# Attention, mixture of experts and ELU layer on one core: GpSimd instead of SyncE issues the transfers that place the attended global rows

## Chip, cores and metric

The kernel runs on one core of a Trainium2 chip. The metric is device time in microseconds (us) of one execution. The core's engines are TensorE (PE; its weight loads are PEld), VectorE (DVE), ScalarE (ACT), GpSimd (POOL) and SyncE (SP). SyncE, ScalarE and GpSimd each issue transfers (DMAs) from a queue of their own (SPq, ACTq, POOLq), and 16 DMA engines carry them out.

## What is computed

All arrays are float32. Three layers follow one another:

```python
# 1. local and global attention: batch 4, 8 heads, 512 local rows, 32 global rows, head_dim 64
k_all, v_all = concat(k_g, k_l), concat(v_g, v_l)
out_g = softmax(q_g @ k_all.T / 8) @ v_all                      # global rows see every key
s_l = concat(q_l @ k_g.T / 8, where(|i - j| <= 32, q_l @ k_l.T / 8, -1e9))
out_l = softmax(s_l) @ v_all                                    # local rows: global keys and a window
x = concat(out_g, out_l)  ->  (4 * 544 = 2176 rows, 8 * 64 = 512 columns)
# 2. mixture of 8 experts, each row to its best one
e = argmax(x @ w_gate); gate = softmax(x @ w_gate)[e]; eom = sigmoid(x @ w_output_gate)[e]
x = gate * eom * (relu(x @ w1[e]) @ w2[e])                      # 512 -> 1024 -> 512
# 3. last layer
h = x @ w_in; g = where(h > 0, h, exp(min(h, 0)) - 1); return g @ w_out   # 512 -> 2048 -> 512
```

## The kernel before

The program is written out by engine: each engine has its own instruction stream, and semaphores (`wait_ge`, `then_inc`) order them. A transfer adds 16 to its semaphore when it has landed.

**Attention.** The 32 pairs of batch and head are taken as 16 pairs of heads, two of them to a duo j (`DUOS` = 8), and each duo has five steps r. Steps 0, 1 (first pair) and 3, 4 (second pair) are local rows; step 2 (`GLOBAL`) is the duo's global rows. Scores of step r are made by TensorE while the probabilities of step r - 2 are transposed (`attn_P`, L1325 and L1334) and the output of step r - 3 is made (`attn_O`, L1354, L1359, L1370). GpSimd packs the probabilities of the global keys of each local step into `PX` (`pack_px`, L604), which L1334 transposes, and loads the V rows of the global keys of the next duo in steps 0 and 1 (`load_vg`, L546 and L548, five transfers). VectorE scales each output and writes it: local rows to the tiles `X` (L930), global rows to `XS` (L935), which holds them by head. Each such write adds 1 to s_X, so a batch, which is two duos, is complete at s_X = 10 (b + 1), and its last global rows are there two earlier.

**The seam.** The experts want x by whole rows. `place_global(b)` (L449 to L453) moves the global rows of batch b from `XS` into the last of the 17 x tiles, by four transfers of 16 KB within the on-chip memory, each of 32 partitions by 2 by 64 elements; each adds 16 to s_xg. `store_x(b)` (L444 to L447) stores the 512 local rows of batch b, 1 MB, to the scratch tensor `x_rows` in HBM, and `store_globals` (L455 to L458) two batches' global rows. SyncE does all of these in one order, after its last attention load: `store_x` and `place_global` for b = 0, 1, 2, with `store_globals(0, 2)` behind b = 1; then `place_global(3)`; then, with s_O and s_X at 40, `store_x(3)` and `store_globals(2, 4)`; then the weights of expert 1 (L474, L478), once the first gather has landed, and the later weights (L442).

Routing starts in the last duo: TensorE transposes each x tile (`route_T`, L1411), multiplies four tiles' transposes by the gate weights (`route_L`, L1428), and brings the logits back to rows (`route_back`, L1436); ScalarE and VectorE copy between these. The last group holds the last tile alone, so `route_T(16)` waits for s_xg at 256, that is for all 16 placements. Meanwhile the first two slots of expert 0 are filled early: VectorE works out their rows (L1012 to L1019), and GpSimd gathers these from `x_rows` (L640), for which the first two batches' stores must have landed (s_xe). TensorE transposes the gathered rows (`slot_T`, L1489), and `slot_H` (L1507) and `slot_Y` (L1530) are an expert's two products. Within `slot_H(0)` it makes the counts from which VectorE sorts all rows by expert. Some 20 slots of 128 rows follow, and then the last layer (L1608, L1618), in chunks of 3 and 4 tiles.

**GpSimd's order** is: constants, `pack_px` of duo 0, a loop of the sequencer over duos 1 to 7 with four `pack_px` and two `load_vg` each, then the early gathers, the later gathers (L625) with the stores of the slots' results (L632), and at the end the scatter of the output rows (L659).

Of the kernel before, what the change touches and what calls it, by code (L numbers as in the profile page):

```python
# [17 lines left out]
def local_global_attention_moe_elu(nc, q_l, k_l, v_l, q_g, k_g, v_g,  # L18
                                   w_gate, w_output_gate, w1, w2, w_in, w_out, out):
    B, H, SL, D = q_l.shape  # L20
    SG = q_g.shape[2]
# [10 lines left out]
    DUOS = PAIRS // 2  # L32
    STEPS = 5
    LAST = STEPS * DUOS
    B_STEPS = STEPS * H // 4
# [11 lines left out]
    TT = N // P  # L47
# [23 lines left out]
    def place(at, name, shape, dt):  # L71
        n = 2 if dt == BF16 else 4
        for d in shape[1:]:
            n *= d
        return nc.alloc_sbuf_tensor_at(name, shape, dt, offset=at), at + -(-n // 32) * 32
# [8 lines left out]
    X, at = place(at, "x_tiles", [P, TT, DM], F32)  # L84
# [52 lines left out]
    XS, at = place(hT_at, "x_global_by_head", [P, DUOS, D], F32)  # L137
# [128 lines left out]
    with ctx:  # L266
# [14 lines left out]
        def sem(name):  # L281
            return ctx.enter_context(nc.semaphore(name))
# [15 lines left out]
        s_O, s_re, s_ri, s_X = sem("attended"), sem("sum_eps"), sem("sum_inverse"), sem("x_written")  # L298
        s_xg = sem("x_global_moved")
# [69 lines left out]
        def _(sp):  # L369
# [74 lines left out]
            def store_x(b):  # L444
                sp.wait_ge(s_X, B_STEPS * (b + 1))
                sp.dma_start(x_rows[b * (SG + SL) + SG:(b + 1) * (SG + SL), :].rearrange("(t p) c -> p t c", p=P),
                             X[:, b * QT:(b + 1) * QT, :]).then_inc(s_xe if b < EARLY else s_xst, 16)  # L447

            def place_global(b):  # L449
                sp.wait_ge(s_X, B_STEPS * (b + 1) - 2)  # L450
                columns = X[SG * b:SG * b + SG, TT - 1, :].rearrange("p (j g d) -> p j g d", j=2, d=D)
                for g in range(4):
                    sp.dma_start(columns[:, :, g, :], XS[g * SG:(g + 1) * SG, 2 * b:2 * b + 2, :]).then_inc(s_xg, 16)  # L453

            def store_globals(b0, b1, stored):  # L455
                sp.wait_ge(s_xg, 16 * 4 * b1)
                sp.dma_start(x_rows.rearrange("(b r) c -> b r c", b=B)[b0:b1, 0:SG, :],
                             X[SG * b0:SG * b1, TT - 1, :]).then_inc(stored, 16)  # L458

            for b in range(B - 1):  # L460
                store_x(b)
                place_global(b)
                if b == EARLY - 1:
                    store_globals(0, EARLY, s_xe)

            sp.wait_ge(s_yst, 16 * YPAD)
            place_global(B - 1)
            sp.wait_ge(s_O, LAST)
            sp.wait_ge(s_X, LAST)
            store_x(B - 1)  # L470
# [25 lines left out]
            for n in range(PIECES):  # L496
                r, c = divmod(n if n < HALF else SECOND[n - HALF], F2 // PC)
# [21 lines left out]
        def _(pool):  # L519
# [21 lines left out]
            def load_vg(j, z, first=False):  # L541
                i = 2 * j + z
                two = bass.ds(2 * i, 2)
                if not first:
                    pool.wait_ge(s_O, STEPS * j if z else STEPS * j - 2)
                pool.dma_start(VW[0:SG, z, 0, :, 0, :], vg_p[:, two, :]).then_inc(s_vg[z], 16)  # L546
                for n in range(QT):
                    pool.dma_start(VG[n * SG:(n + 1) * SG, z, n, :],  # L548
                                   vg_p[:, bass.ds(2 * i + n % 2, 1), :].rearrange("s o d -> s (o d)")
                                   ).then_inc(s_vg[z], 16)  # L550

            pool.wait_ge(s_vz, 1)
            for z in range(2):
                load_vg(0, z, first=True)
# [43 lines left out]
            def pack_px(j, r, first=False):  # L598
                c, n = PX_OF[r], STEPS * j + r
                pool.wait_ge(s_exp, n + 1)  # L600
                if not first:
                    pool.wait_ge(s_P2, n - (2 if r < 2 else 3) + 1)
                pool.sem_inc(s_pxgo, 1)
                nc.gpsimd.tensor_copy(PX[:, c, :, :], SM[SM_OF[r]][:, :, 0:SG]).then_inc(s_px, 1)  # L604

            pool.wait_ge(s_rc, 10 + B)
            for r in (0, 1, 3, 4):
                pack_px(0, r, first=r < 2)
            with pool.Fori(1, DUOS) as j:
                for r in (0, 1, 3, 4):  # L610
                    pack_px(j, r)
                    if r < 2:
                        load_vg(j, r)

            def load_x(s):

                pool.wait_ge(s_row, s + 1)
                if not isinstance(s, int):
                    pool.wait_ge(s_Tx, s)

                    pool.wait_ge(s_pm, s - 2)
                    nc.gpsimd.tensor_tensor(pmark[:, 1:2], pmark[:, 0:1], pmark[:, 0:1], ALU.add).then_inc(s_pm, 1)
                elif s > 0:
                    pool.wait_ge(s_Tx, s)
                pool.indirect_dma_start(xrow[:, :], None, x_rows[:, :],  # L625
                                        bass.IndirectOffsetOnAxis(ap=rowbuf[:, :], axis=0)).then_inc(s_xrow, 16)
# [1044 lines left out]
```

## Time and profile before

| | |
|---|---|
| time, 3 runs | 842.28 us median (842.16 to 843.89) |
| the profiled execution | 840.24 us, span 838.5 us |
| busy share of the span | PE 95%, PEld 77%, DVE 51%, ACT 49%, POOL 14% |
| chain that ended last | PE 85%, ACT 4%, DVE 3%, issue 3%, POOL 2%, SPq 1%, DMA 1% |
| TensorE's granted clock, mean | 0.988 |
| transfers | 87.68 MB, mean 105 GB/s |
| SyncE's queue | 68.15 MB; GpSimd's 17.31 MB; ScalarE's 1.62 MB |

The busy shares say that TensorE is nearly always at work. The chain that ended last is the list of what the end waited for, followed back from the last instruction; a stretch of it in which TensorE does not stand is a stretch in which the kernel waited for another engine or for a transfer. Durations are those of one profiled execution. The granted clock is a share of TensorE's full clock, averaged over a stretch.

### The profile page before, as it was taken

The page shows a single profiled execution, that of the slowest core. Times are in us where ns is not written, and L with a number is a line of the kernel's source. Part 1 is how long each engine was busy: PE and PEld are TensorE (multiplying, and loading weights), DVE is VectorE, ACT ScalarE, POOL GpSimd, SP SyncE. Part 2 cuts the span into 40 slices and gives each one's busy share as a digit, 9 for nine tenths or more (in the row PEclk, how much of TensorE's full clock was granted, in tenths as well). Part 3 has the DMA queues.
Part 4 walks back from the last instruction along what each step waited for, and adds up shares of the span by engine and source line. Part 5 has one row for each costly group of instructions (what it writes and reads, how often), then busy time and mean ns, then how long its engine had stood idle before and what let it go on. Part 6 is the DMA issues. An engine that isn't in the chain of part 4 may idle for free.

```text
span 838.5 us, 17382 instructions
## 1 busy us (share of the span) xinstructions
PE 792.7 (95%) x5117; PEld 648.2 (77%) x5118; DVE 431.8 (51%) x1137; ACT 406.7 (49%) x942; POOL 115.1 (14%) x232
## 2 busy tenths in 40 slices
PE   4999999888999999999999999999999899999994
PEld 3676776566888888878878898888899788889994
DVE  2667678477574563575276653334344343443441
ACT  5889998234253453574165444333334343334332
POOL 8233443001111111101100001000100100001001
PEclk9999999999999999999999999999999999999998
DMA  9677674571171671786155011001101100011001
GB/s 189 169 172 180 160 171 140 197 284 51 39 250 57 218 250 60 255 269 214 41 184 168 26 39 39 1 13 39 50 1 39 52 1 1 26 26 51 0 26 38
DMA packets 106976, 87.68 MB, mean 105 GB/s; under 512 B 76532, under 2 KB 77812, under 8 KB 106932
## 3 DMA queue, kind: packets, MB, share of 16 engines
q1 hardware_dynamic: 95492, 68.15, 28.1%
q0 software_dynamic: 7600, 17.31, 6.1%
q10 hardware_dynamic: 3840, 1.62, 0.9%
q8 instruction: 28, 0.46, 0.2%
q14 instruction: 16, 0.13, 0.1%
HBM read 71.59 MB, written 15.20 MB: 104 GB/s over the span
## 4 chain that ended last, share of the span: by engine, by line
PE 85%; ACT 4%; issue 3%; DVE 3%; POOL 2%; SPq 1%; DMA 1%; ACTq 1%; POOLq 0%; DVEq 0%
PE ps L1618 23%; PE ps L1608 22%; PE ps L1507 12%; PE ps L1530 12%; PE ps L1519 2%; PE ps L1325 2%; PE ps L1359 2%; PE ps L1282 2%; PE ps L1305 2%; PE ps L1354 1%; PE ps L1587 1%; PE ps L1489 1%; ACT scores L695 1%; SPq L453 1%; ACT weights_hi L705 1%
## 5 line engine op out<-in xcount | busy, mean ns | idle before, releaser
L851 ACT ACTIVATE h_relu<-ps 128x384 f32<-128x384 f32 (+1 forms) x80 | 42.7, 534 | 168.5 <-DVE h_min L1254 164.4
L1608 PE MATMUL ps<-x2T_hi,weights_hi 128*128 128x384 f32 (+1 forms) x320 | 115.0, 359 | 3.4 <-issue 2.6
L1608 PE MATMUL ps<-x2T_hi,weights_lo 128*128 128x384 f32 (+1 forms) x320 | 114.5, 358 | 0.0
L1608 PE MATMUL ps<-x2T_lo,weights_hi 128*128 128x384 f32 (+1 forms) x320 | 114.2, 357 | 0.0
L1618 PE MATMUL ps<-weights_hi,elu_hi 128*128 128x512 f32 x272 | 108.1, 398 | 0.6 <-DVE weights_lo L940 0.6
L1618 PE MATMUL ps<-weights_lo,elu_hi 128*128 128x512 f32 x272 | 107.6, 395 | 0.0
L1618 PE MATMUL ps<-weights_hi,elu_lo 128*128 128x512 f32 x272 | 107.2, 394 | 0.0
L1258 DVE SCALAR_TENSOR_TENSOR h_relu<-h_min,h_relu 128x384 f32<-128x384 f32 (+1 forms) x80 | 48.9, 612 | 90.7 <-ACT h_min L852 90.7
L1254 DVE TENSOR_SCALAR h_min<-ps 128x384 f32<-128x384 f32 (+1 forms) x80 | 48.7, 608 | 77.2 <-PE ps L1608 77.2
L1261 DVE TENSOR_TENSOR elu_lo<-h_relu,elu_hi 128x384 fp32r<-128x384 f32 (+1 forms) x80 | 48.9, 612 | 50.9 <-ACT elu_hi L854 50.9
L854 ACT ACTIVATE elu_hi<-h_relu 128x384 fp32r<-128x384 f32 (+1 forms) x80 | 45.6, 570 | 54.2 <-DVE h_relu L1258 54.2
L1608 PEld LDWEIGHTS ps<-x2T_hi,weights_hi 128*128 128x128 f32 x320 | 60.1, 188 | 11.8 <-issue 4.0
L659 POOL DMA_INDIRECT out_rows_all<-out_rows,out_rows_numbers x17 | 16.6, 976 | 373.0 <-ACT out_rows L868 370.3
L1608 PEld LDWEIGHTS ps<-x2T_lo,weights_hi 128*128 128x128 f32 x320 | 60.1, 188 | 8.3 <-issue 1.6
L1530 PE MATMUL ps<-weights_hi,hT_hi 128*128 (+1 forms) x160 | 64.9, 406 | 0.2 <-DVE hT_lo L988 0.2
L1608 PEld LDWEIGHTS ps<-x2T_hi,weights_lo 128*128 128x128 f32 x320 | 60.1, 188 | 5.0
L1530 PE MATMUL ps<-weights_hi,hT_lo 128*128 (+1 forms) x160 | 63.2, 395 | 0.0
L1530 PE MATMUL ps<-weights_lo,hT_hi 128*128 (+1 forms) x160 | 63.2, 395 | 0.0
L1618 PEld LDWEIGHTS ps<-weights_hi,elu_hi 128*128 128x128 f32 x272 | 51.1, 188 | 11.5 <-issue 0.9
L1618 PEld LDWEIGHTS ps<-weights_hi,elu_lo 128*128 128x128 f32 x272 | 51.0, 188 | 10.9
L1618 PEld LDWEIGHTS ps<-weights_lo,elu_hi 128*128 128x128 f32 x272 | 51.1, 188 | 9.8
L1507 PE MATMUL ps<-weights_hi,xT_hi 128*128 (+1 forms) x160 | 53.5, 416 | 3.9 <-DVE weights_lo L940 1.8
(259 smaller groups left out, 1449.6 us busy)
## 6 DMA issues: line engine op xcount, KB each, us to landing
stage_a<-in_moe_w SPq DMA_DIRECT2D x64, 256.0 KB, 3.9
stage_b<-in_moe_w SPq DMA_DIRECT2D x48, 256.0 KB, 5.1
y_sorted<-y_row POOLq DMA_DIRECT2D x20, 256.0 KB, 2.5
x_rows<-x_tiles SPq DMA_DIRECT2D x4, 1024.0 KB
expert_raw<-in_moe_w SPq DMA_DIRECT2D x4, 1024.0 KB, 11.6
q_rows<-in_q_l SPq DMA_DIRECT2D x30, 128.0 KB, 3.1
v_windows<-in_v_l SPq DMA_DIRECT2D x15, 256.0 KB, 3.1
k_rows<-in_k_l SPq DMA_DIRECT2D x28, 128.0 KB, 3.0
```

Source lines behind the costliest of these rows:

```text
L851: act.activation(rl[:, f % 2, 0:w], bank(U_B[f % 2], w), ACT.Relu).then_inc(s_rl, 1)
L854: act.activation(gh[:, f % 4, 0:w], rl[:, f % 2, 0:w], copy).then_inc(s_gh, 1)
L1254: dve.tensor_scalar(mn[:, f % 2, 0:w], bank(U_B[f % 2], w), 0.0, None, ALU.min).then_inc(s_mn, 1)
L1258: dve.scalar_tensor_tensor(rl[:, f % 2, 0:w], mn[:, f % 2, 0:w], -1.0, rl[:, f % 2, 0:w], ALU.add, ALU.add).then_inc(s_g, 1)
L1261: dve.tensor_tensor(gl[:, f % 4, 0:w], rl[:, f % 2, 0:w], gh[:, f % 4, 0:w].bitcast(F32), ALU.subtract).then_inc(s_gl, 1)
L1282: m = pe.transpose(bank(b)[:, j * P:(j + 1) * P], row[:, z, j, :, :].rearrange("p h d -> p (h d)"), ident[:, :])
L1305: m = pe.matmul(ps[u * QU:(u + 1) * QU, h * BANK + at:h * BANK + at + KEYS], qT[d, z, q * QU:(q + 1) * QU], kT[d, z, q, :], start=True, st ...
L1325: m = pe.transpose(bank(PT1_B)[:, t * P:(t + 1) * P], sm[:, t, SG:KEYS], ident[:, :])
L1507: m = pe.matmul(bank(H_B + c), x[:, k * P:(k + 1) * P], w[:, bass.ds(w0 + k * F + c * PC, PC)], start=(k == 0 and x is xTh and w is wh), s ...
L1530: m = pe.matmul(bank(Y_B), h[:, k * P:(k + 1) * P], w[:, bass.ds(w0 + k * DM, DM)], start=(k == 0 and h is hTh and w is wh), stop=(k == KF ...
L1608: a = pe.matmul(bank(U_B[f % 2], w), wt[:, k * F2 + f * P:k * F2 + (f + 1) * P], x[:, k, 0:w], start=(k == 0 and x is x2h[z] and wt is wh) ...
L1618: a = pe.matmul(bank(Z_B[n]), g[:, f % 4, n * P:(n + 1) * P], wt[:, JW + f * DM:JW + (f + 1) * DM], start=(f == 0 and g is gh and wt is wh ...
```

## The change

`place_global` moves from SyncE's stream to GpSimd's, with the same wait for s_X and the same four transfers. On GpSimd the loop over duos 1 to 7 is written out, so that j is a number of the program, and `place_global(0)`, `(1)` and `(2)` stand behind the `pack_px` of step 3 of duos 2, 4 and 6; `place_global(3)` stands behind the last `pack_px` of duo 7. SyncE's order keeps its stores and the wait for s_yst.

```diff
--- before.py
+++ after.py
@@ -446,12 +446,6 @@
                 sp.dma_start(x_rows[b * (SG + SL) + SG:(b + 1) * (SG + SL), :].rearrange("(t p) c -> p t c", p=P),
                              X[:, b * QT:(b + 1) * QT, :]).then_inc(s_xe if b < EARLY else s_xst, 16)
 
-            def place_global(b):
-                sp.wait_ge(s_X, B_STEPS * (b + 1) - 2)
-                columns = X[SG * b:SG * b + SG, TT - 1, :].rearrange("p (j g d) -> p j g d", j=2, d=D)
-                for g in range(4):
-                    sp.dma_start(columns[:, :, g, :], XS[g * SG:(g + 1) * SG, 2 * b:2 * b + 2, :]).then_inc(s_xg, 16)
-
             def store_globals(b0, b1, stored):
                 sp.wait_ge(s_xg, 16 * 4 * b1)
                 sp.dma_start(x_rows.rearrange("(b r) c -> b r c", b=B)[b0:b1, 0:SG, :],
@@ -459,12 +453,10 @@
 
             for b in range(B - 1):
                 store_x(b)
-                place_global(b)
                 if b == EARLY - 1:
                     store_globals(0, EARLY, s_xe)
 
             sp.wait_ge(s_yst, 16 * YPAD)
-            place_global(B - 1)
             sp.wait_ge(s_O, LAST)
             sp.wait_ge(s_X, LAST)
             store_x(B - 1)
@@ -548,6 +540,12 @@
                     pool.dma_start(VG[n * SG:(n + 1) * SG, z, n, :],
                                    vg_p[:, bass.ds(2 * i + n % 2, 1), :].rearrange("s o d -> s (o d)")
                                    ).then_inc(s_vg[z], 16)
+
+            def place_global(b):
+                pool.wait_ge(s_X, B_STEPS * (b + 1) - 2)
+                columns = X[SG * b:SG * b + SG, TT - 1, :].rearrange("p (j g d) -> p j g d", j=2, d=D)
+                for g in range(4):
+                    pool.dma_start(columns[:, :, g, :], XS[g * SG:(g + 1) * SG, 2 * b:2 * b + 2, :]).then_inc(s_xg, 16)
 
             pool.wait_ge(s_vz, 1)
             for z in range(2):
@@ -606,11 +604,14 @@
             pool.wait_ge(s_rc, 10 + B)
             for r in (0, 1, 3, 4):
                 pack_px(0, r, first=r < 2)
-            with pool.Fori(1, DUOS) as j:
+            for j in range(1, DUOS):
                 for r in (0, 1, 3, 4):
                     pack_px(j, r)
                     if r < 2:
                         load_vg(j, r)
+                    if r == 3 and j % 2 == 0:
+                        place_global(j // 2 - 1)
+            place_global(B - 1)
 
             def load_x(s):
```

## Rows read from the trace of the kernel before

**Rows 1.** The page's chain that ended last, share of the span by source line.

```profile
PE ps L1618 23%; PE ps L1608 22%; PE ps L1507 12%; PE ps L1530 12%; PE ps L1519 2%; PE ps L1325 2%; PE ps L1359 2%; PE ps L1282 2%; PE ps L1305 2%; PE ps L1354 1%; PE ps L1587 1%; PE ps L1489 1%; ACT scores L695 1%; SPq L453 1%; ACT weights
```

**Rows 2.** Chain in order of time, 128 to 180 us: start us, length us, what.

```profile
144.48 0.99 PE ps L1428 x8
...
153.32 2.75 SPq L453
...
158.69 0.62 SPq L453
...
160.63 1.81 DMA x_tiles<-x_global_by_head
...
163.17 1.91 PE ps L1428 x8
...
168.90 4.58 PE ps L1507 x12
...
173.62 2.86 PE ps L1507 x12
```

**Rows 3.** TensorE's timeline: start us, length us, instruction, [idle before, releaser].

```profile
63.69 0.27 PE L1334 MATMUL ps<-ident,probs_global_keys 128*128 128x128 f32 x1
...
66.81 0.27 PE L1334 MATMUL ps<-ident,probs_global_keys 128*128 128x128 f32 x1
...
158.12 1.02 PE L1436 MATMUL ps<-sum_of_parts,logitsT 128*128 128x16 f32 x8
162.48 0.69 PE L1411 MATMUL ps<-ident,x_tiles 128*128 128x128 f32 x2 [3.34 <-DMA x_tiles<-x_global_by_head]
...
166.77 0.63 PE L1489 MATMUL ps<-ident,x_row 128*128 128x128 f32 x4
```

**Rows 4.** Windows: length, busy PE, PEld, DVE, ACT, POOL, then PEclk, DMA share, GB/s.

```profile
142.00:144.00 2.00, 2.00 (x30) 1.44 (x31) 1.91 (x13) 1.96 (x5) 0.29 (x1) 1.00 1.05 402
...
162.00:164.00 2.00, 1.52 (x10) 0.49 (x10) 0.29 (x1) 0.28 (x1) 0.00 (x0) 0.54 0.83 309
...
168.00:170.00 2.00, 1.49 (x5) 1.23 (x6) 1.90 (x7) 0.03 (x1) 0.96 (x1) 0.75 1.04 408
```

**Rows 5.** SyncE's queue, timeline of its transfer issues: start us, length us, issue.

```profile
140.51 4.03 SPq L453 DMA_DIRECT2D x_tiles<-x_global_by_head  x4
...
152.20 0.39 SPq L446 DMA_DIRECT2D x_rows<-x_tiles  x1
152.64 8.59 SPq L453 DMA_DIRECT2D x_tiles<-x_global_by_head  x8
```

**Rows 6.** GpSimd's timeline: start us, length us, instruction, [idle before, releaser].

```profile
60.91 0.29 POOL L604 COPY probs_global_keys<-scores 128x128 f32<-128x128 f32 x1 [1.32 <-ACT scores L695]
63.78 0.29 POOL L604 COPY probs_global_keys<-scores 128x128 f32<-128x128 f32 x1 [2.57 <-ACT scores L695]
...
146.06 0.29 POOL L604 COPY probs_global_keys<-scores 128x128 f32<-128x128 f32 x1 [3.17 <-ACT scores L695]
158.16 1.04 POOL L640 DMA_INDIRECT x_row<-x_rows,early_rows  x1 [11.81 <-DMA x_rows<-x_tiles]
```

**Rows 7.** Source line 548: duration ns min/median/max of an issue, and landing.

```profile
L548 POOL DMA_DIRECT2D v_global_blocks<-in_v_g x64: 496/496/530, 8.6 to 139.4; - x64
...
DMA to landing us min/median/max: 1.7/2.5/4.1
```

**Rows 8.** Source line 453, on SyncE's queue: landing.

```profile
DMA to landing us min/median/max: 1.8/3.2/5.3
```

**Rows 9.** Source line 640, the two early gathers on GpSimd: landing.

```profile
DMA to landing us min/median/max: 3.5/4.8/6.1
```

**Rows 10.** VectorE's timeline: start us, length us, instruction.

```profile
147.29 0.28 DVE L935 TENSOR_SCALAR x_global_by_head<-ps,row_inverse 128x64 f32<-128x64 f32 x1 [0.52 <-PE ps L1370]
...
154.14 0.16 DVE L1019 SCALAR_TENSOR_TENSOR early_rows<-early_rows_hi,ps 128x1 uint32<-128x1 f32 x1
...
154.62 0.42 DVE L930 TENSOR_TENSOR x_tiles<-ps,row_inverse 128x256 f32<-128x256 f32 x1
```

## The prediction

> **What bounds the kernel now.** I read the page's chain by engine and line first: lines of TensorE lead it, and one line of SyncE's queue, L453, stands among its entries with 1% [rows 1]. That line is the one that the change moves, so the transfers are not hidden everywhere. The chain in order of time then shows where: between 152.9 and 160.6 us, at the seam between attention and the experts, the chain runs through issues of L453 and through the landing of the last of them, which took 1.81 us [rows 2]. TensorE's timeline gives what that costs: it finished `route_back(2)` at 158.12 + 1.02 = 159.14 and then stood idle for 3.34 us until the placed rows landed; then it transposed the last x tile (`route_T(16)`, which waits for s_xg at 256) [rows 3].
>
> Why the rows came so late is in SyncE's timeline. SyncE reaches `store_x(0)` only after its last attention load, so all 16 placements, four stores of 1 MB and two small ones share one stretch in one queue. Four placements took 4.03 us to issue behind `store_x(0)`; the eight of `place_global(2)` and `place_global(3)` took 8.59 us behind `store_x(2)`, one of them 2.75 us alone [rows 2, 5]. The data of the last placement was there long before: VectorE wrote the last head's global rows at 147.29 + 0.28 = 147.57 [rows 10], while SyncE issued its last four from 158.7 on [rows 2]. The delay is the queue's, not the data's.
>
> The granted clock has a share in the price. It was 1.00 in 142 to 144 us, 0.54 in 162 to 164 and 0.75 in 168 to 170 (1.00 is 2.4 GHz, and its other level is 1.2 GHz) [rows 4]. It fell behind TensorE's idle stretch. The eight matmuls of `route_L(3)` took 1.91 us there, and those of `route_L(1)` 0.99 us at full clock; the first half of `slot_H(0)` took 4.58 us, the second, the same twelve matmuls, 2.86 us [rows 2].
>
> **SyncE's side of the change.** Sixteen issues leave its queue. `store_x(1)`, `store_globals(0, 2)` and `store_x(2)` follow `store_x(0)` at once from 140.5 us; `store_x(2)` stood at 152.20 [rows 5]. I cost this at nothing: SyncE's next order with a deadline is `store_x(3)`, which needs s_X at 40, and VectorE writes the last of x at 154.62 + 0.42 = 155.04 [rows 10]. The 3.1 MB ahead of it take 8 us at the 402 GB/s that 142 to 144 us show [rows 4], so they have landed by about 150. `store_x(3)` goes at 155.1 instead of behind the placements.
>
> **GpSimd's side.** It has 16 more issues. The trace has no placement on its queue; the nearest rows are the 64 issues of L548 there, 0.496 us each and 0.530 at most, with 1.7 to 4.1 us to landing [rows 7]. Those carry 8 KB, these 16 KB; on SyncE's queue the same transfers landed in 1.8 to 5.3 us [rows 8]. I take 0.54 us an issue, so four are 2.2 us; the bounds are 2.0 us and the 4.03 us that four took on SyncE [rows 5, 7].
>
> The first twelve lie behind `pack_px(2, 3)`, `(4, 3)` and `(6, 3)`. In duo 2 that copy ended at 60.91 + 0.29 = 61.20, and the next copy began at 63.78, after 2.57 us of idle time for ScalarE's exponentials [rows 6]. The wait for s_X is met there: it asks for steps of the duo before. So 2.2 us and the wait fit. If they did not, the next cover is TensorE's order: the copy of step 4 ended at 64.07, and TensorE used it at 66.81, the one of step 3 at 63.69 [rows 3, 6]. Four issues may therefore take 2.57 + 2.74 = 5.3 us before attention is delayed. Behind them in GpSimd's order stand that copy and the V loads of the next duo, which are asked for three steps later. The loop written out takes away register work and a jump per duo, also under this cover: nothing either way, from both bounds.
>
> The last four: GpSimd ends its last copy at 146.06 + 0.29 = 146.35 [rows 6], waits for s_X at 38 until 147.6, and issues until 147.6 + 2.2 = 149.8. Behind that wait stands only the early gather, which has until about 155. With the slowest landing in the rows, 5.3 us, s_xg is at 256 by 155.1 us; with 4.03 us of issue it is 157. TensorE asks at 159.14 [rows 3]. This wait should vanish, with 2 us to spare at worst: **gain 3.34 us**.
>
> **What is late next.** TensorE's next foreign need is `slot_T(0)`, which reads the first gathered rows, at 166.77 now and 163.4 then [rows 3]. GpSimd issued that gather at 158.16, after 11.81 us for the early stores [rows 6]. With the early stores landed, the gather waits only for the row numbers, which VectorE finished at 154.14 + 0.16 = 154.30 [rows 10]. Issued at about 155, with 3.5 to 6.1 us to landing [rows 9], it is there at 158.5 to 161.1. It now shares the DMA engines with `store_x(3)`, which is why I keep the 6.1. Behind `slot_T(0)` each step waits for the step before: VectorE's sort starts with the counts that TensorE makes within `slot_H(0)`, and the slots and the last layer are TensorE's own work, nearly without gaps. I see nothing with a fixed time that would take the shift back; expert 1's 4 MB are ordered behind the first gather and move with it.
>
> **The clock's share.** With TensorE running through 159.14, `route_L(3)` directly follows work at full clock. I take its surcharge as gone: 1.91 - 0.99 = **0.92 us** [rows 2], with a lower bound of 0. For `slot_H(0)` the rows leave 4.58 - 2.86 = 1.72 us open [rows 2]. The clock had come back to 1.00 and fell again at about 169 [rows 4], and before that fall lay the chain of small matmuls, transposes and copies from 165 to 168.9, which the change does not touch. So I stay near the low end and take **0.6 us**, with bounds 0 and 1.72. The page "TensorE: Matmul & The Clock Gate" of the Trainium skill says in Part 4 (PE-mode transpose) that transposes do not count as activity in the way that other matmuls do. By that rule the fall before `slot_H(0)` would stay and the sum would be 4.26 us; without it, it could be up to 5.98.
>
> **Sum.** 3.34 + 0.92 + 0.6 = 4.86 us. The profiled execution had a span of 838.5 and a time of 840.24 us, so it would come to 835.4. The runs' median is 842.28, 2.04 above that execution; the same gain makes it **837.4 us**.
>
> **Rivals.**
> (a) The shift without the clock. The wait goes, and the clock falls in another step of the same seam: 3.34 us or somewhat less, about 839.1. For it: the chain of small steps stays as it is, and where the clock changes can differ between executions. Against: the fall at 162 came after idle time that goes. Chance 0.22; the forecast itself (4 to 6 us) has 0.60.
> (b) Another wait takes its place. If the first gather lands 3 us later than its slowest row, at 164, because `store_x(3)` now runs beside it, then `slot_T(0)` waits and 1 to 3 us of the gain go: 839.5 to 841.5. For it: in the kernel before, that store was issued behind the eight placements, at 152.64 + 8.59 = 161.2 at the earliest [rows 5], after most of the gather's way. Against: 1.25 MB are 3.1 us at 402 GB/s [rows 4]. Chance 0.08.
> (c) The change does nothing: the placements are still late, because they are starved behind the stores on the shared DMA engines and land only after 162 us, 12 us after their issue. That gives 842.3. Against: GpSimd's transfers landed in at most 4.1 us under attention's loads [rows 7]. Chance 0.04.
> (d) Slower: descriptor work stalls GpSimd. It decides from 5.3 / 4 = 1.33 us an issue. At 2.75 us, the slowest that SyncE had [rows 2], four are 11 us, TensorE waits 5.7 us for packed probabilities in each of three duos, and the last four still land near 163: 17 us slower, 859. Against: 64 issues with none over 0.53 us [rows 7], while VectorE worked beside them. Chance 0.04, with 0.02 for small losses of other sorts. The page "SBUF — State Buffer" of the Trainium skill describes this mechanism (the "DVE blocks DMA" trap): while VectorE holds the port pair that it shares with GpSimd, descriptors can't be written, and a transfer of 620 ns took 3100. By that figure four would take over 12 us and rival (d) would be met.
>
> **Range and chances.** A change within 0.2% (1.7 us) is about what a measurement of this kernel can't tell from none. The likeliest case spans gains of 3.9 to 6.2 us, 836.1 to 838.4. With (a) and half of (b), and something for a seam that gives back more than I saw, the range is 835.3 to 840.3. Faster by over 0.2%: 0.60 + 0.22 + most of (b), 0.88. Within: the rest of (b) and (c), 0.07. Slower: 0.05.
>
> **What would show it.** Right: no idle stretch of TensorE ahead of L1411 near 159 us, L453's successor on GpSimd in four groups with 0.5 to 0.6 us an issue near 61, 93, 125 and 148 us, stores issued one behind another on SyncE from 140, the early gather at about 155, L1428 in about 1 us, and everything from `slot_H(0)` on shifted by the same 4 to 6 us to the end. Wrong: a wait of L1334 for GpSimd in duos 2 to 6, issues on GpSimd over 1.3 us, a wait of L1489 for the first gather, or a shift at `slot_H(0)` that is gone by the last layer.

## The result and the profile after

Before took 841.95 us (median of 6 runs, 840.84 to 843.89), after 834.9 us (6 runs, 831.23 to 836.54). The ratio is 0.9906 with a 95% interval of 0.9886 to 0.9927, so the change makes the kernel 7.05 us faster. I had forecast a gain of 4.86 us and 837.4 us, with a range down to 835.3. The sign and the removed wait hold; the gain is larger than forecast, the time lies 0.4 us below the range, and the part of the gain that comes from TensorE's clock was sized too low (see below). The two profiled executions differ by less than the medians: 840.24 and 835.37 us, 4.87 apart. That this is the 4.86 us of the forecast is luck: as shown below, 4.34 us of it lie where the forecast put them, and the rest is the balance of differences elsewhere.

TensorE's timeline of the kernel after, at the seam (start us, length us, instruction, [idle before, releaser]). It answers to [rows 3]:

```profile
156.68 1.02 PE L1437 MATMUL ps<-sum_of_parts,logitsT 128*128 128x16 f32 x8
157.54 0.41 PE L1412 MATMUL ps<-ident,x_tiles 128*128 128x128 f32 x2
157.89 1.07 PE L1429 MATMUL ps<-xT_route,w_gates 128*32 128x512 f32 x8
...
160.98 0.63 PE L1490 MATMUL ps<-ident,x_row 128*128 128x128 f32 x4
```

Most lines stand one lower than before (L1411 is now L1412). `route_T(16)` follows `route_back(2)` with no idle time: the wait of 3.34 us is gone. The matmuls of `route_L(3)` take 1.07 us where they took 1.91.

SyncE's queue after, timeline of its issues, answering to [rows 5]:

```profile
138.90 1.11 SPq L446 DMA_DIRECT2D x_rows<-x_tiles  x2
140.05 1.00 SPq L451 DMA_DIRECT2D x_rows<-x_tiles  x1
141.10 13.02 SPq L446 DMA_DIRECT2D x_rows<-x_tiles  x2
```

`store_x(0)` and `(1)` leave from 138.90, the first store of global rows at 140.05 and `store_x(2)` at 141.10, none of them behind a placement. `store_x(3)`, which waits for its data, is the second issue of the third line.

GpSimd after, timeline and then the groups of source lines 548 (placements) and 641 (early gathers), answering to [rows 6, 7, 9]:

```profile
59.39 0.29 POOL L602 COPY probs_global_keys<-scores 128x128 f32<-128x128 f32 x1 [1.84 <-ACT scores L696]
59.96 2.13 POOL L548 DMA_DIRECT2D x_tiles<-x_global_by_head  x4 [0.28 <-issue]
62.21 0.29 POOL L602 COPY probs_global_keys<-scores 128x128 f32<-128x128 f32 x1
...
146.42 2.12 POOL L548 DMA_DIRECT2D x_tiles<-x_global_by_head  x4 [1.51 <-DVE x_global_by_head L936]
153.75 1.06 POOL L641 DMA_INDIRECT x_row<-x_rows,early_rows  x1 [5.21 <-DVE early_rows L1020]
```

```profile
L548 POOL DMA_DIRECT2D x_tiles<-x_global_by_head x16: 533/538/543, 60.0 to 148.0; - x16
...
DMA to landing us min/median/max: 1.6/3.0/5.2
```

```profile
L641 POOL DMA_INDIRECT x_row<-x_rows,early_rows x2: 968/1012/1057, 153.8 to 162.4; - x2
...
DMA to landing us min/median/max: 6.6/6.8/7.1
```

Four placements take 2.13 us, between two packing copies, and the last four are issued at 146.42 while TensorE is still in attention. The early gather leaves 4.4 us earlier than before, but needs 7.10 us to land where it needed at most 6.1 [rows 9].

The chain of the kernel after in order of time (start us, length us, what), answering to [rows 2]:

```profile
153.75 7.10 DMA x_row<-x_rows,early_rows
160.85 0.14 issue
160.98 0.63 PE ps L1490 x4
...
163.11 4.58 PE ps L1508 x12
...
167.83 2.86 PE ps L1508 x12
```

L453's entries are gone. In their place stands the early gather, which landed at 160.85. `slot_T(0)` began at 160.98, 0.14 us behind the end of `route_back(3)` (159.77 + 1.07, from TensorE's timeline). The gather is at the point of becoming the bound. `slot_H(0)`'s first half still takes 4.58 us and its second 2.86. The windows say why (length, busy PE, PEld, DVE, ACT, POOL, then PEclk, DMA share, GB/s), answering to [rows 4]:

```profile
158.00:160.00 2.00, 1.55 (x12) 0.48 (x12) 1.18 (x3) 0.44 (x2) 0.00 (x0) 1.00 0.40 140
...
164.00:166.00 2.00, 2.00 (x6) 1.51 (x6) 1.72 (x7) 0.42 (x2) 0.00 (x0) 0.50 1.01 412
166.00:168.00 2.00, 2.00 (x10) 1.44 (x9) 0.13 (x1) 0.11 (x1) 0.00 (x0) 0.76 1.03 424
```

The first fall of the clock is gone, the second is still there, at its lower level of 1.2 GHz in 164 to 166 us.

For the experiments each trace is divided in three. The **seam** runs from the end of `route_back(2)` to the start of `slot_H(1)`: 159.14 to 178.91 before, 19.77 us, and 157.70 to 173.13 after, 15.43 us. So this pair has 4.34 us of its 5.0 us of span there: 3.34 of wait and 1.00 of clock. **Attention**, up to the end of `route_back(2)`, ended 1.44 us earlier after. That lead was there before the first moved placement: the packing copy ahead of it began at 59.39 us, against 60.91 before. Both traces have 3.4 us of half clock near the start of attention, before at 20 to 26 us, after at 15 to 20. The **rest**, from `slot_H(1)` to the end, was 659.59 against 660.37 us.

### The profile page after: what moved, and what is told of

Its sections match the earlier page's. It is cut to its first block, busy times and chain, and to the rows that moved or that the text cites. A ratio compares the mean times of both kernels' runs of the same rounds, so it can differ in the third digit from the quotient of the medians.

```text
span 833.5 us, 17225 instructions
## 1 busy us (share of the span) xinstructions
PE 790.6 (95%) x5117; PEld 647.1 (78%) x5118; DVE 431.5 (52%) x1137; ACT 406.7 (49%) x942; POOL 123.8 (15%) x248
## 4 chain that ended last, share of the span: by engine, by line
PE 85%; ACT 4%; issue 3%; DVE 3%; POOL 2%; DMA 1%; ACTq 1%; POOLq 0%; DVEq 0%
PE ps L1619 23%; PE ps L1609 22%; PE ps L1508 13%; PE ps L1531 12%; PE ps L1520 2%; PE ps L1360 2%; PE ps L1326 2%; PE ps L1283 2%; PE ps L1306 2%; PE ps L1355 1%; PE ps L1490 1%; PE ps L1588 1%; ACT scores L696 1%; DMA x_row<-x_rows,early_rows 1%; ACT weights_hi L706 1%
```

## The experiments

Each group was compared with the kernel before on its own chip; a ratio is that of the time to the kernel before, with its 95% interval. "Filler" matmuls write a bank that nobody reads; no kernel below leaves out any of the reference's work.

**Both kernels again.** The question was how much of the gain and of the seam is the same in each execution.

> The kernel before once more, for a second trace and for the clock of every execution. Clock theory (the wait that goes is worth 3.3 us in every execution, and the rest of the measured 7 us is how much of the seam falls into stretches at half clock, which differs between executions): the executions spread by 2 to 4 us and the longer ones have the lower mean clock; the new trace has the same idle 3.3 us before L1411, but its stretches at 1.2 GHz at other places. Theory of the written-out loop (GpSimd's loop code delays attention): the trace again has TensorE's route_back(2) near 158 us, with no more than 0.3 us of difference. Ratio to before 1.000.

> The changed kernel once more. Clock theory: 831 to 837 us again, median near 835, the short executions with a mean clock of 0.994 or more, the long ones near 0.988; attention's end differs between the two traces of this kernel by up to 1.5 us, as between before and after. Theory of the written-out loop: attention ends again 1.4 us earlier than in either trace of the kernel before.

Before again: 841.62 us, ratio 1.0002 [0.9985, 1.0018]. After again: 837.34 us, 0.9943 [0.9922, 0.9963], 4.9 us faster. TensorE's timelines, first of before again, then of after again:

```profile
158.29 1.02 PE L1436 MATMUL ps<-sum_of_parts,logitsT 128*128 128x16 f32 x8
163.01 0.69 PE L1411 MATMUL ps<-ident,x_tiles 128*128 128x128 f32 x2 [3.70 <-DMA x_tiles<-x_global_by_head]
163.62 1.94 PE L1428 MATMUL ps<-xT_route,w_gates 128*32 128x512 f32 x8
...
166.38 1.89 PE L1436 MATMUL ps<-sum_of_parts,logitsT 128*128 128x16 f32 x8 [0.20 <-DVE logitsT L969]
```

```profile
162.13 1.02 PE L1437 MATMUL ps<-sum_of_parts,logitsT 128*128 128x16 f32 x8
...
163.34 1.07 PE L1429 MATMUL ps<-xT_route,w_gates 128*32 128x512 f32 x8
...
165.22 1.06 PE L1437 MATMUL ps<-sum_of_parts,logitsT 128*128 128x16 f32 x8 [0.45 <-DVE logitsT L970]
```

The windows of 165 to 170 us, in the same order (length, busy PE, PEclk, DMA share, GB/s):

```profile
165.00:170.00 5.00, 4.59 (x26) 0.50 1.00 339
```

```profile
165.00:170.00 5.00, 4.03 (x29) 1.00 0.61 188
```

The seams are 22.26 and 13.70 us, 8.6 us apart where the first pair had 4.3. Before again, everything from the wait to the middle of `slot_H(0)` ran at half clock; in the seam of after again, nothing did. But after again lost 4 us earlier, in attention, where the clock fell twice and TensorE waited 2.56 us for a load of V. That load is one of SyncE's, and the wait, at 43.62 us, lies ahead of the first moved placement.

**The loop written out, and nothing else.**

```diff
-            with pool.Fori(1, DUOS) as j:
+            for j in range(1, DUOS):
```

> Only the loop of GpSimd written out, placements stay on SyncE. Clock theory: nothing, 0 us within 0.2%, and the idle 3.3 us before L1411 stand as before. Theory of the written-out loop: 1.4 to 1.5 us faster (840.5), because attention ends earlier.

841.95 us, 1.0003 [0.9983, 1.0024]; the wait before L1411 is there, 2.90 us. The loop itself is worth nothing, as costed.

**The queue changed, the loop kept.** All 16 placements on GpSimd, behind the last packing copy. The last eight count on a semaphore of their own, which the lines below leave out.

```diff
-            for j in range(1, DUOS):
+            with pool.Fori(1, DUOS) as j:
...
-                    if r == 3 and j % 2 == 0:
-                        place_global(j // 2 - 1)
-            place_global(B - 1)
+            for b in range(B):
+                place_global(b)
```

> All 16 placements on GpSimd, but behind its last packing copy, with its loop kept; the last eight count on a second semaphore. GpSimd issues from about 144.9 us, 16 at 0.54 us, the last four at about 151.4 to 153.6. Theory that leaving SyncE's queue is what counts: TensorE's wait before L1411 is gone all the same, and the time is that of the changed kernel plus what the early gather loses, since the early global rows are placed only at about 150 and their store follows: 1 to 2 us over the changed kernel, 836 to 837. Theory that the early placement matters: most of the gain is gone, 839 to 841.

841.44 us, 0.9996 [0.9976, 1.0016]: no gain. GpSimd's timeline, then SyncE's queue:

```profile
147.95 8.42 POOL L548 DMA_DIRECT2D x_tiles<-x_global_by_head  x16 [0.43 <-issue]
160.37 1.06 POOL L641 DMA_INDIRECT x_row<-x_rows,early_rows  x1 [4.00 <-issue]
```

```profile
153.29 0.69 SPq L451 DMA_DIRECT2D x_rows<-x_tiles  x1
```

TensorE's idle stretch before `route_T(16)` is down to 1.43 us (the profile names no releaser; the slowest placement took 5.8 us to land), but now the store of the early global rows leaves at 153.29, 13 us later than in the kernel after, and the gather at 160.37, though the row numbers were there at 155.46 and the placements issued by 156.37: of what the gather waits for, only the early stores were left. `slot_T(0)` began at 166.62, as before the change. I had expected one of two times, 836 to 837 or 839 to 841 us, and the run gave no gain at all. The seam is 19.05 us, but the rest 661.04, and why the rest is long here is not shown. Leaving SyncE's queue is not enough; the early placements must be early.

**SyncE's own order changed, GpSimd's not.** The placements of batches 0 to 2, then the early stores, then the placements of batch 3, then `store_x(2)`. Here too a second semaphore is left out of the lines.

```diff
             for b in range(B - 1):
-                store_x(b)
                 place_global(b)
-                if b == EARLY - 1:
-                    store_globals(0, EARLY, s_xe)
+            for b in range(EARLY):
+                store_x(b)
+            store_globals(0, EARLY, s_xe)
+            place_global(B - 1)
+            store_x(EARLY)
             sp.wait_ge(s_yst, 16 * YPAD)
-            place_global(B - 1)
```

> All transfers stay on SyncE, in another order: the placements of batches 0, 1 and 2 ahead of the stores, and those of batch 3 ahead of store_x(2), on a second semaphore. Theory of the queue (the delay is that placements stand behind 1 MB stores in one queue, whichever engine issues them): the last four placements are issued after the 2.1 MB of stores of batches 0 and 1, by 152, and land by 155, so TensorE's wait goes and the seam is as short as in the changed kernel, 836 to 838. Theory that SyncE's queue itself or its issue cost is to blame: 12 issues at 0.6 us put store_x(0) off by 7 us to 147.5, the early stores land at about 155 to 156, the gather at 161 to 162, and half of the gain is left, 839.

843.82 us, 1.0011 [0.9998, 1.0024]. SyncE's queue:

```profile
140.94 8.87 SPq L453 DMA_DIRECT2D x_tiles<-x_global_by_head  x12
149.85 1.14 SPq L446 DMA_DIRECT2D x_rows<-x_tiles  x2
...
152.13 4.78 SPq L453 DMA_DIRECT2D x_tiles<-x_global_by_head  x4
```

Sixteen issues cost SyncE 13.65 us in this order, against 16.07 us in the kernel before. The wait before `route_T(16)` shrinks to 1.87 us, and the stores come so late that `slot_T(0)` waits 2.84 us for its gather and starts at 170.00. The seam is 23.69 us. Both of my theories, 836 to 838 and 839 us, missed: nothing is gained. Together the last two say what the change does: in both orders on SyncE the placements stand behind its last attention load, which it issues by about 140 us, while GpSimd issues them in free time near 60, 91 and 123 us. Placements between SyncE's attention loads were not tried, so the runs show that the early place counts, and not that it has to be GpSimd's queue.

**The early gather first.** `store_x(3)` waits until the first gather has landed.

```diff
+            sp.wait_ge(s_xrow, 16)
             store_x(B - 1)
             store_globals(EARLY, B, s_xst)
-            sp.wait_ge(s_xrow, 16)
```

> The changed kernel, with store_x(3) and the late global rows' store held until the first early gather has landed. In the changed kernel that gather took 6.6 to 7.1 us beside this store and held slot_T(0) by 0.14 us in one trace; alone it took 3.5 us in the kernel before. Theory that the gather is now the edge of the seam and costs in a part of the executions: landing in 3.5 to 4.5 us, the executions spread less and the time is 0 to 0.5 us under the changed kernel. Rival: the stores that now go later and beside expert 1's 4 MB delay the sort or the weights, 0.5 to 2 us slower.

836.23 us, 0.9918 [0.9895, 0.9941]. The group of source line 641:

```profile
DMA to landing us min/median/max: 3.5/5.3/7.0
```

The first gather lands in 3.5 us instead of 7.1, so the store beside it is what slows it. `slot_T(0)` followed `route_back(3)` at 162.42 without the 0.14 us of the kernel after, and the ratio's interval overlaps those of the kernel after. The gather is at the edge, and costs nothing that the times can tell.

**The clock filled in, with and without the change.** Fillers stand where TensorE is idle in the seam: 15 in the wait for the placements (in the variant of before alone), and 5 between the small steps ahead of `slot_H(0)` (in both).

```diff
+            def keep_busy(n):
+                for _ in range(n):
+                    pe.matmul(bank(Y_B)[:, 0:P], ident[:, :], ident[:, :], start=True, stop=True)
...
+                    if c == GROUPS - 1:
+                        keep_busy(2)
                     route_back(c - 1)
...
+                    if u + 2 == 16:
+                        keep_busy(15)
...
             unit(len(UNITS) - 1)
+            keep_busy(2)
             route_back(GROUPS - 1)
+            keep_busy(1)
             slot_H(0, between=counts)
```

> The kernel before, with 15 matmuls of the identity by itself ahead of route_T(16), where TensorE idles for 2.9 to 3.7 us, and 2, 2 and 1 more in its short waits before slot_H(0); their results are read by nobody, so nothing of the output changes. The placements stay late. Clock theory (the stretches at half clock come from TensorE's idle and sparse time, and cost the kernel before 1.5 us in the one trace and 3.7 to 4.2 us in the two later ones): the clock stays at 1.00 more of the time in 160 to 175 us, the stretch from the end of route_back(2) to the start of slot_H(1) is 18 to 20 us instead of 19.8 to 22.3, and the time is 1 to 3 us under the kernel before, near 839.5. Rival (the clock's fall has another cause, or such matmuls don't hold it): the same low stretches, and 0 to 1 us slower by the fillers.

> The changed kernel with the 2, 2 and 1 fillers in the short waits before slot_H(0) only. Clock theory: slot_H(0) runs at full clock more often (one of the two traces of the changed kernel had its first half in 4.58 us, the other in 3.04), so 0 to 1 us faster than the changed kernel, near 836; the gain over the kernel b_filled is what the placement gives without the clock, 3 to 4 us. Rival: 0.2 to 0.6 us slower than the changed kernel.

Before with fillers: 835.55 us, 0.9913 [0.9888, 0.9938]. After with fillers: 832.28 us, 0.9863 [0.9842, 0.9884]. TensorE's timeline of before with fillers (each filler shows as two instructions):

```profile
158.35 1.02 PE L1436 MATMUL ps<-sum_of_parts,logitsT 128*128 128x16 f32 x8
159.22 3.59 PE L1442 MATMUL ps<-ident 128*128 128x128 f32 x30
163.27 0.44 PE L1411 MATMUL ps<-ident,x_tiles 128*128 128x128 f32 x2 [0.46 <-DMA x_tiles<-x_global_by_head]
163.64 1.06 PE L1428 MATMUL ps<-xT_route,w_gates 128*32 128x512 f32 x8
```

The placements are as late as ever, 163.27, and yet the kernel gains as much as by the whole change. No step of the seam runs at half clock any more; it takes 17.65 us, against 19.77 to 22.26 in the traces of before so far. But the rest was shorter too, 654.58 us against 658.02 to 659.59, and no theory of mine had that: I had expected 839.5 us. With the clock held up in both, the change brought 835.55 - 832.28 = 3.3 us. So the fillers did something else as well, which the next group separates.

**Five matmuls behind the seam.** In every trace without fillers TensorE stops twice at the same place of the last layer. Its timeline in the kernel before, and then in the kernel before with five fillers ahead of the sort's matmuls (from the second comparison of that kernel):

```profile
665.91 0.39 PE L1618 MATMUL ps<-weights_hi,elu_lo 128*128 128x512 f32 x1
667.57 0.49 PE L1608 MATMUL ps<-x2T_hi,weights_hi 128*128 128x512 f32 x1 [1.27 <-issue]
...
670.59 0.39 PE L1608 MATMUL ps<-x2T_hi,weights_hi 128*128 128x512 f32 x1 [1.37 <-issue]
```

```profile
665.62 0.40 PE L1620 MATMUL ps<-weights_hi,elu_lo 128*128 128x512 f32 x1
665.85 0.39 PE L1610 MATMUL ps<-x2T_hi,weights_hi 128*128 128x512 f32 x1
```

"Issue" means that the profile shows nothing that TensorE waited for. The edit, the same in both kernels, stands behind the seam:

```diff
             slot_H(1)
+            for _ in range(5):
+                pe.matmul(bank(Y_B)[:, 0:P], ident[:, :], ident[:, :], start=True, stop=True)
             sort(3, 4, SR_B, ohr, rhs_id)
```

> The changed kernel with five matmuls of the identity, read by nobody, at a place where TensorE stands and waits for the sort anyway (ahead of the first sort, 1.25 us of idle time). The kernels with fillers had no stop of TensorE near 665 us any more, where all others stand twice for 1.3 to 2.0 us at L1608 with nothing to wait for, and their part behind the seam was 4 us shorter. Theory of the code's place (what stands ahead of the last layer's loop shifts its instructions, and the stop depends on where they lie): the two stops are gone here too, the seam is as in the changed kernel (13.7 to 15.4 us), and the time is 2.5 to 4 us under it. Rival (the fillers gained all by the clock): the stops stay and the time is that of the changed kernel within 0.5 us.

> The same five matmuls at the same place in the kernel before. Theory of the code's place: 2.5 to 4 us under the kernel before, 838.5 to 840, with a seam of 20 to 22 us; then the fillers of b_filled, 835.6, gave 3 to 4 us by the clock on top. Rival: no gain here, and b_filled gained all its 7.4 us by the clock.

> The changed kernel itself a third time, on the same chip as the three others: the first two comparisons gave 0.9906 and 0.9943 of the kernel before. If both belong to one distribution, this one lies between 0.990 and 0.995, 835 to 838 us.

Before with five more: 837.62 us, 0.9937 [0.9916, 0.9957]. After with five more: 833.29 us, 0.9883 [0.9856, 0.9911]; plain after in the same group 833.81 us, 0.9888 [0.9869, 0.9908]. The stops are gone in both. In before with five more the rest is 654.73 us, 3.3 less than the 658.0 of the two traces that, like it, have no half clock near 360 us. By the medians before gained 5.8 us, more than that, and after 0.5 us, nothing clear of the intervals, where I had expected 2.5 to 4 us. The theory of the code's place holds for the trace, and its size by the medians stays uncertain. Plain after, at 833.81 us, lies below the 835 to 838 that I had expected of it. With five more matmuls in both, the change is worth 837.62 - 833.29 = 4.3 us in this group.

**The cover exceeded.** Rival (d) says that too long a stretch of issues holds TensorE up. Here each of the first twelve placements is split in four, so 16 issues stand where 4 did.

```diff
+            def place_global(b, parts=2):
...
+                rows, cut = SG // parts, 2 if parts > 1 else 1
                 for g in range(4):
+                    for n in range(parts):
+                        for c in range(cut):
```

> The changed kernel with each early placement cut into 16 transfers instead of 4 (the last batch keeps its 4). GpSimd then issues for 16 x 0.53 = 8.5 us between two packing copies, where the prediction has 5.3 us of cover. Cover theory: TensorE waits for the copy of step 4 (L1335) in duos 2, 4 and 6, about 3 us each, and the time is 7 to 10 us over the changed kernel, 843 to 846. Rival (the cover is larger than worked out, because the steps that follow catch up): under 3 us slower.

849.21 us, 1.0061 [1.0039, 1.0083]. GpSimd, then TensorE, then a window of this kernel:

```profile
62.31 7.66 POOL L552 DMA_DIRECT2D x_tiles<-x_global_by_head  x16 [0.19 <-issue]
```

```profile
70.32 0.48 PE L1341 MATMUL ps<-ident,probs_global_keys 128*128 128x128 f32 x1 [2.48 <-POOL probs_global_keys L608]
```

```profile
70.00:75.00 5.00, 4.68 (x29) 2.74 (x30) 1.27 (x6) 1.34 (x6) 3.25 (x8) 0.50 0.48 106
```

16 issues take 7.66 us, over the cover of 5.3 us that I had worked out, by 2.4; TensorE waited 2.48, 2.48 and 1.35 us in the three duos. That is 6.3 us, and attention ended 13.3 us later than in plain after of the same group (172.77 against 159.43). Behind each wait stood half clock, 13.7 us of it in all up to 150 us against 3.4 in plain after, and together the waits cost about twice their own length. By the medians the kernel is 849.21 - 833.81 = 15.4 us slower than plain after; I had expected 7 to 10, from the waits alone.

**Clock and wait apart, at equal code.** Both kernels with the five matmuls, and both with the fillers, on one chip.

> Second run of the kernel before with its code moved by five matmuls, beside the three others on one chip, so that the four can be compared with one another. 0.993 to 0.996 of the kernel before.

> Second run of the kernel before with fillers. Both this one and b_shift lack the stop at L1608, so their difference is the clock at the seam alone. Clock theory: 2 to 4 us under b_shift_2 (the traces' seams were 17.7 and 22.4 us). Theory that the clock is worth no more than the 1.5 us of the prediction: 0 to 1.5 us under it.

> Second run of the changed kernel with its code moved. Against b_shift_2 this is the change with the code's place of both held equal: 5 to 7 us under it by the seams of all traces (21.4 and 14.5 us on average), 4.9 by the prediction's sum.

> Second run of the changed kernel with fillers. Against b_filled_2 it is the removed wait without the clock: 3 to 4 us under it. Against a_shift_2 it is what the clock still costs the changed kernel: 0 to 1.5 us under it.

| | us | ratio [95%] |
|---|---|---|
| before, five matmuls | 838.34 | 0.9966 [0.9948, 0.9983] |
| before, fillers | 833.9 | 0.9917 [0.9897, 0.9936] |
| after, five matmuls | 831.75 | 0.9880 [0.9862, 0.9898] |
| after, fillers | 831.32 | 0.9878 [0.9859, 0.9898] |

None of the four has the stop. Here the whole change is worth 838.34 - 831.75 = 6.6 us, against 4.3 us for the same two kernels in the group before. Fillers alone, with the placements as late as before, bring 838.34 - 833.9 = 4.4 us, by the clock. The change on top of them brings 833.9 - 831.32 = 2.6 us, which is the wait (3.3 us in the first comparison of these two). Fillers on top of the change bring 0.4 us, which is within the intervals. So 6.6 - 2.6 = 4.0 us of the change are the clock in this group. Each of these differences is uncertain by about 2 us, since the intervals of the ratios are 0.3 to 0.4% wide.

## Why the forecast was right in its mechanism and short in its size

The seams of the traces without fillers, in us (column "half clock": time at 1.2 GHz between 160 and 180 us, from windows of 5 us; between 175 and 195 us for the split placements, whose seam is later):

| placements on | trace | wait | seam | half clock |
|---|---|---|---|---|
| SyncE | before | 3.34 | 19.77 | 6.8 |
| SyncE | before again | 3.70 | 22.26 | 13.6 |
| SyncE | loop written out | 2.90 | 21.23 | 13.7 |
| SyncE | five matmuls | 3.79 | 22.44 | 13.7 |
| SyncE | five matmuls, second | 2.80 | 20.29 | 10.3 |
| GpSimd | after | 0 | 15.43 | 3.4 |
| GpSimd | after again, third, five matmuls | 0 | 13.70, 13.92, 13.68 | 0 |
| GpSimd | gather first, placements split, five matmuls second | 0 | 15.11, 15.21, 15.15 | 3.4 to 3.5 |

- **Removed wait, 3.34 us: right.** It is gone in every trace with early placements on GpSimd. Its mean in the five traces above it is 3.31 us, and the kernels with the clock held up give 3.3 and 2.6.
- **GpSimd's issues, 0.54 us each, hidden: right.** 0.533 to 0.543 us, 2.13 us for four, between two packing copies; landing 1.6 to 5.2 us, as on SyncE's queue [rows 8]. The cover of 5.3 us was right as well for two of the three duos: 7.66 us of issues were followed by 2.48 us of waiting there, and by 1.35 in the third. Rival (d), and with it the 3100 ns of the page "SBUF — State Buffer" of the Trainium skill (the "DVE blocks DMA" trap), didn't occur: no one of the 16 issues was over 0.543 us, though VectorE worked through attention beside them.
- **The loop written out, nothing: right** (1.0003).
- **What is late next: right in kind, 1 us too low.** I took 6.1 us as the slowest landing of the early gather; it took 7.1, because `store_x(3)` runs beside it (3.5 us without). With its issue at 153.75 instead of 155 it came 0.14 us late: the mechanism of rival (b), at a small part of its price of 1 to 3 us. The page "DMA: Bandwidth & Descriptors" of the Trainium skill says, under "Issuing engines are not separate DMA queues", that all engines' transfers interleave on the same 16 DMA engines, and that a second issuing engine saves only the sequencer's time to issue, usually small. The first half agrees with the 7.1 against 3.5 us. The second half was large here: the 16 issues held SyncE for 13.65 us in one order, and held the stores or the placements behind them.
- **The clock's share, 0.92 + 0.6 = 1.52 us: this is the step that failed.** The mean seam fell from 21.20 to 14.60 us, by 6.6; 3.3 of it is the wait, so 3.3 us is the clock. The runs at equal code gave 4.0 us for it, with the uncertainty said above. TensorE's timelines divide the clock's part (us, means of the five and the seven traces, from start to start; the first half of `slot_H(0)` ends where the matmuls of the counts begin):

| stretch | placements on SyncE | on GpSimd | gained | in the sum |
|---|---|---|---|---|
| `route_T(16)` to `route_back(3)` | 3.14 | 2.23 | 0.9 | 0.92 |
| `route_back(3)` to `slot_H(0)` | 4.22 | 3.15 | 1.1 | 0 |
| first half of `slot_H(0)` | 4.94 | 3.75 | 1.2 | 0.6 |

These three are 3.2 us, and 0.15 us more come from `route_T(16)`, which now begins that much before `route_back(2)` ends. The first term was right. The second stretch was put at nothing, and the prediction gives no reason; in its one trace `route_back(3)` and `slot_T(0)` ran at full clock, and in the four others `route_back(3)` took 1.89 us instead of 1.07 and the stretch 4.5 us instead of 3.05. The third term was half of what it measured. The trace that I read was the mildest of five, with 6.8 us at half clock where the others had 10.3 to 13.7. I also priced a gain from that mild execution against a median that lay 2.04 us above it; that offset may in part be the very clock that the change gives back, but no run shows its make-up. With 3.3 in the place of 1.52 the sum is 6.6 us and the time 835.6.
- **The bound on `slot_H(0)`, 0 to 1.72, holds for the mean** of 1.2 us, though single executions lie further apart, 5.1 to 5.2 against 2.88 us for the first half. The fall of the clock ahead of it stays in four of seven executions with early placements on GpSimd. The page "TensorE: Matmul & The Clock Gate" of the Trainium skill says in Part 4 that transposes don't count as other matmuls do. By that the fall should stay in all seven; in three it did not. With ordinary matmuls put into the gaps none of four executions had it. That agrees with Part 1 of the page, by which activity releases a clock that rests at its lower level.

**What stays open.** Three comparisons of the same pair gave 0.9906, 0.9943 and 0.9888, that is 7.1, 4.9 and 9.6 us, more apart than their intervals suggest. So it is partly luck on which side of the range's end a single comparison fell. The traces show what differs, the places at which the clock falls outside the seam (around 20, 45, 150 and 360 us), but not why it falls there in one execution and not in another. The last place matters for the size. TensorE waits about 1.8 us for VectorE there in the traces of all these kernels, and half clock follows in six of the nine traces with early placements on GpSimd, and in two of the nine others. With five matmuls in both kernels the rest was 656.65 and 656.83 us with the change, where the fall stood, against 654.73 and 655.11 without it, so about 1.8 us of the seam's gain was given back. Whether the change brings that fall about, or chance does, is not shown. And what TensorE waits for at its two stops near 665 us was not found.

## What to carry to other kernels

An idle stretch of TensorE of about 3 us cost its own length here and as much again behind it, where small dependent steps followed (3.3 us and 3.3 us); cost both, and read the clock from several executions before you price it. Where a queue holds small transfers that someone waits for behind large ones, move them to where an issuing engine has free time before the large ones start: reordering within the late queue, or a late move to another, gained nothing here. Work out the cover of the new place in us (5.3 here, 2.13 used): beyond it the move turns into a loss.

## What the runs showed beyond this

- TensorE's two stops of together 2.6 to 3.0 us in the last layer stand in all ten traces without added matmuls and in none of the eight with them. Five are enough, 1.2 us of work by the 3.59 us of fifteen, within the seam or behind it. The kernel before gained 0.63% and 0.34% by that (0.9937 [0.9916, 0.9957], 0.9966 [0.9948, 0.9983]). Code that only moves can hide or fake an effect of this size, so variants should be compared with equal counts of instructions. The ten traces without added matmuls are of seven kernels; what these change in the code of SyncE and GpSimd did not remove the stops. The page "Runtime: NRT & Kernel Launch" of the Trainium skill says under "Instruction fetch mechanics" that an engine's instruction memory is refilled in blocks as it runs; no run here shows whether that is the cause.
- Fillers are a cheap remedy where a gap cannot be closed: in one comparison 20 of them in before were worth 4.4 us more than five that only shift the code.
- The best kernels measured are after with fillers, 0.9863 [0.9842, 0.9884] and 0.9878 [0.9859, 0.9898] in two comparisons, and after with five matmuls, 0.9883 and 0.9880; they can't be told apart.
